# Slot table in two parts, a second set of split first-layer weights, and small tiles turned by VectorE

### What is the reference?

```python
x = attn_out.transpose(0, 2, 1, 3).reshape(2304, 512)
logits = x @ w_gate                              # 8 experts
e_idx = np.argmax(logits, axis=1)
gate_w = softmax(logits)[np.arange(N), e_idx]    # (+1e-9 in the sum)
eom = 1 / (1 + np.exp(-(x @ w_output_gate)))
for e in range(8):
    mask = e_idx == e
    h = np.maximum(x[mask] @ w1[e], 0.0)         # 512 -> 1024
    out[mask] = gate_w[mask, None] * eom[mask, e, None] * (h @ w2[e])
```

### What was edited?

- The late table (80 columns) is made in two parts: columns 3 to 7 in the first tiles' work (`tiles(EARLY_TILES, NEAR)`), the 75 others in the third tile's; each part has products of its own.
- The first layer's split weights get a second set (`w_hi1`, `w_lo1`), which every other big expert uses; the first-layer splits of the expert at place 2 move to the third tile of the opening, those of place 4 to the small tile at place 1, those of place 6 stay in the small tile at place 5; second-layer splits stay in the expert's own first tile.
- Small experts' weights have one buffer per layer in place of two. Loads of the first layer wait for `small_read`, those of the second for `small_free`, and are interleaved with the big experts' loads.
- `x_small` is copied from the turned rows without waiting for the split; in small tiles it stands ahead of that split, in big tiles behind it.
- In small tiles the hidden rows are turned by VectorE in 32 by 32 blocks (`V.transpose`), straight into `hid_small`; TensorE's turns of them and ScalarE's copies are gone.
- A big expert's first tile starts its first product before the low part of its rows is there (`opens`).

```diff
-    w_hi, w_lo = w_hi0, w_lo0
-
-    w_small = [[sb(f"w_small{u}{n}", [P, KD, 1024]) for n in range(2)] for u in range(2)]
+    w_small = [sb("w_small0", [P, KD, 1024]), sb("w_small1", [P, KF, DM])]
+    w_hi1, w_lo1 = [sb(name, [P, KD, 1024], f32r) for name in ("w_hi1", "w_lo1")]
+
+    def weights(e, k, lo=False):
+
+        hi_lo = w_lo0 if lo else w_hi0
+        if k < KD and e // 2 % 2 == 1:
+            return (w_lo1 if lo else w_hi1)[:, k, :]
+        return hi_lo[k // KD][:, k % KD, :]
+
     x_small = sb("x_small", [P, KD, QT])
-    hid_small = sb("hid_small", [P, 2, KF // 2, QT])
+    hid_small = sb("hid_small", [P, KF, QT])
...
-    LATE_SLOTS = STK[:, 1, 0:2 * (ES - EARLY_TILES)]
+    NEAR_SLOTS = STK[:, 1, 0:2 * (NEAR - EARLY_TILES)]
+    FAR_SLOTS = TAIL[:, 0:2 * (ES - NEAR)]
...
-            def load_small(e):
-                u = e // 2 % 2
+            def load_small(e, layer):
                 x = expert_at(e)
-                sp.dma_start(w_small[u][0][:, :, :], w1[x, :, :].rearrange("(n r) f -> r n f", r=P)).then_inc(ld_small[u][0], 16)
-                sp.dma_start(w_small[u][1][:, :, :].rearrange("r m (n d) -> r (m n) d", n=2),
-                             w2[x, :, :].rearrange("(n r) d -> r n d", r=P)).then_inc(ld_small[u][1], 16)
-
-            def load_expert(e):
+                if layer == 0:
+                    wait(sp, small_read, e // 2)
+                    sp.dma_start(w_small[0][:, :, :], w1[x, :, :].rearrange("(n r) f -> r n f", r=P)).then_inc(ld_small[0], 16)
+                else:
+
+                    wait(sp, small_free, e // 2)
+                    for q in range(4):
+                        rows = slice(q * F // 4, (q + 1) * F // 4)
+                        sp.dma_start(w_small[1][q * QT:(q + 1) * QT, :, :],
+                                     w2[x, rows, :].rearrange("(c r) d -> r c d", r=QT)).then_inc(ld_small[1], 16)
+
+            def load_layer(e, layer):
                 x = expert_at(e)
-                for k in range(PC):
-                    sp.wait_ge(lo_done, split_no(e - 2, k))
+                for k in range(layer * KD, (layer + 1) * KD):
+                    sp.wait_ge(lo_done[layer], split_no(e - 2, k))
                     load_piece(e, x, k)
 
-            sp.wait_ge(slots_done, 1)
-            load_small(1)
-            load_small(3)
-            load_expert(4)
-            sp.wait_ge(small_free, 1)
-            load_small(5)
-            load_expert(6)
-            sp.wait_ge(small_free, 2)
-            load_small(7)
+            sp.wait_ge(slots_done, 2)
+            load_small(1, 0)
+            load_small(1, 1)
+            load_layer(4, 0)
+            load_small(3, 0)
+            load_layer(4, 1)
+            load_small(3, 1)
+            load_layer(6, 0)
+            load_small(5, 0)
+            load_layer(6, 1)
+            load_small(5, 1)
+            load_small(7, 0)
+            load_small(7, 1)
...
+                    if first and e > 0:
+                        act.wait_ge(hidT_lo[1], t)
...
+                    if isinstance(t, int):
+                        act.wait_ge(slots_done, 2)
+                        for k in range(KD):
+                            high(2, k)
...
-                    ahead = lambda *ks: [high(e + 1, k) for k in ks] if first and e < E - 1 else None
+                    ahead = lambda *ks: [high({1: 4, 5: 6}[e], k) for k in ks] if first and e in (1, 5) else None
                     ahead(0)
                     act.wait_ge(hid_mm, 2 * t + 2)
+                    act.wait_ge(hidT_lo[1], t)
                     nc.scalar.activation(hid[0:TL, 0:256], S3[0:TL, 0:256], ACT.Relu).then_inc(relu_act, 1)
                     ahead(1, 2)
-                    next_high(t)
+                    next_high(t, xT_small)
                     ahead(3)
-                    act.wait_ge(hid_turned, 2 * t + 2)
-                    act.wait_ge(y_half, t)
-                    nc.scalar.activation(hid_small[:, 0, :, :], TPB_ps[:, 0, 0:4 * QT], ACT.Copy).then_inc(hidT_hi, 1)
-                    act.wait_ge(y_mm, t)
-                    nc.scalar.activation(hid_small[:, 1, :, :], TPB_ps[:, 1, 0:4 * QT], ACT.Copy).then_inc(hidT_hi, 1)
+                    act.sem_inc(hidT_hi, 2)
                     result(t - 1, not first)
...
-            def all_tiles():
+            def token_tiles():
+
                 link(V.tensor_tensor(r_tile_of[:, :, 0:E], hot, first_f[:, None, 0:E].broadcast_to([P, TT, E]), ALU.mult))
                 link(V.tensor_reduce(r_tile[:, :], r_tile_of[:, :, :], AX.X, ALU.add))
-                columns = ES - EARLY_TILES
                 dve.wait_ge(x_added, G)
-                link(V.tensor_tensor(r_is_tile[:, :, :], r_tile[:, :, None].broadcast_to([P, TT, columns]),
-                                     iota_f[:, None, EARLY_TILES:ES].broadcast_to([P, TT, columns]), ALU.is_equal))
-                V.tensor_tensor(r_in_tile[:, :, :, :], r_is_tile[:, :, :, None].broadcast_to([P, TT, columns, 2]),
-                                digits[:, :, None, :].broadcast_to([P, TT, columns, 2]), ALU.mult).then_inc(in_tile_done, 1)
+
+            def tiles(first, end):
+
+                n, at = end - first, slice(first - EARLY_TILES, end - EARLY_TILES)
+                link(V.tensor_tensor(r_is_tile[:, :, at], r_tile[:, :, None].broadcast_to([P, TT, n]),
+                                     iota_f[:, None, first:end].broadcast_to([P, TT, n]), ALU.is_equal))
+                V.tensor_tensor(r_in_tile[:, :, at, :], r_is_tile[:, :, at, None].broadcast_to([P, TT, n, 2]),
+                                digits[:, :, None, :].broadcast_to([P, TT, n, 2]), ALU.mult).then_inc(in_tile_done, 1)
+
+            def tile_tokens(first, end, table, n):
+                dve.wait_ge(slots_mm, n)
+                tokens(first, end, table).then_inc(slots_done, 1)
 
...
+                def next_small(t):
+                    dve.wait_ge(xT_turned, t + 1)
                     V.tensor_copy(x_small[:, :, :], STK[:, 0, 0:KD * TL].rearrange("r (c s) -> r c s", s=TL)[:, :, 0:QT]).then_inc(xT_small, 1)
...
+                        token_tiles()
+                        tiles(EARLY_TILES, NEAR)
+                        lanes(LAST)
                         scale(LAST, B)
-                        all_tiles()
                     elif t == 1:
                         first_parts(0, t)
                         second_relu(t)
-                        lanes(LAST)
+                        tile_tokens(EARLY_TILES, NEAR, NEAR_SLOTS, 1)
                         next_rows(t)
-                        all_tokens()
                         first_parts(1, t)
                     else:
+                        tiles(NEAR, ES)
 
                         dve.sem_inc(cur_done, EARLY_TILES)
                         dve.sem_inc(xT_small, EARLY_TILES - 1)
                         second_relu(t)
                         next_halves(t)
+                        next_small(t)
                         half_parts(0, t)
                         half_parts(1, t)
+                        tile_tokens(NEAR, ES, FAR_SLOTS, 2)
                         last_counts()
+                        for k in range(KD):
+                            low(2, k)
 
                 def tile(t, first):
                     if isinstance(t, int):
...
-                    ahead = lambda *ks: [low(e + 1, k) for k in ks] if first and e < E - 1 else None
+                    ahead = lambda *ks: [low({1: 4, 5: 6}[e], k) for k in ks] if first and e in (1, 5) else None
                     next_rows_apart(t)
                     for q in range(1, 4):
                         V.tensor_copy(x_ring[q * QT:(q + 1) * QT, ring(t), DM:DM + 1], x_ring[0:QT, ring(t), DM:DM + 1])
                     dve.wait_ge(hid_mm, 2 * t + 2)
+                    dve.wait_ge(hidT_lo[1], t)
                     V.tensor_scalar(hid[TL:P, 0:256], S3[TL:P, 0:256], 0.0, None, ALU.max).then_inc(relu_dve, 1)
                     ahead(0, 1, 2)
-                    next_halves(t)
-                    ahead(3)
-                    dve.wait_ge(hidT_hi, 2 * t + 2)
-                    dve.sem_inc(hidT_lo[0], 1)
-                    dve.sem_inc(hidT_lo[1], 1)
+                    next_small(t)
+                    for f in range(2):
+                        if f == 1:
+                            next_halves(t)
+                            ahead(3)
+                        dve.wait_ge(relu_act, t + 1)
+                        dve.wait_ge(relu_dve, t + 1)
+                        dve.wait_ge((y_half, y_mm)[f], t)
+                        V.transpose(hid_small[:, 4 * f:4 * f + 4, :].rearrange("r c s -> r (c s)"), hid[:, f * P:(f + 1) * P]).then_inc(hidT_lo[f], 1)
...
-            def late_table():
-                pe.wait_ge(in_tile_done, 1)
+            def table(dst, first, end, n):
+
+                pe.wait_ge(in_tile_done, n)
                 pe.wait_ge(lanes_done, TT)
```

(130 more changed lines are left out.)

### What did one profiled run look like?

The page is one execution under the profiler, slowest core; times in us unless marked ns, Lnnn a source line. Parts: engine busy times, 40 slices in busy tenths (PEclk is TensorE's granted clock), DMA queues, the critical chain, the costliest instruction groups (busy, mean ns, idle before and its releaser), DMA issues.

```text
span 456.6 us, 13015 instructions
## 1 busy us (share of the span) xinstructions
PE 438.7 (96%) x4864; PEld 338.3 (74%) x4864; DVE 283.8 (62%) x826; ACT 259.3 (57%) x637; POOL 201.4 (44%) x200
## 2 busy tenths in 40 slices
PE   8999999999999999979999999999999999999993
PEld 6677777767777677757888877678887788887772
DVE  5889888999999998881422267772227622222340
ACT  6889988999998876220322266673227522222363
POOL 7567776769899955304121122331113221111334
PEclk9999999999999999999999999999999999999998
DMA  7234443567633823516970119999411000000000
GB/s 236 83 110 138 132 120 107 178 204 229 204 107 106 288 64 94 175 47 224 394 294 30 47 54 329 374 389 392 165 47 49 25 29 14 24 30 28 32 12 19
DMA packets 45143, 64.14 MB, mean 140 GB/s; under 512 B 7454, under 2 KB 26398, under 8 KB 45088
## 3 DMA queue, kind: packets, MB, share of 16 engines
q1 hardware_dynamic: 40288, 53.81, 35.1%
q0 software_dynamic: 4800, 9.60, 6.2%
HBM read 57.86 MB, written 11.94 MB: 153 GB/s over the span
## 4 chain that ended last, share of the span: by engine, by line
PE 91%; issue 3%; DMA 2%; DVE 2%; ACT 1%; POOL 1%; ACTq 0%; SPq 0%; POOLq 0%; DVEq 0%
PE S L1554 28%; PE S L1737 15%; PE S L1738 14%; PE S L1739 14%; PE STK L1554 5%; PE TP_ps L1554 4%; PE TP_ps L1550 4%; PE STK L1772 2%; PE STK L1550 2%; PE TP_ps L1777 2%; DMA x_ring<-x_tokens,slot_tok_i 2%; PE S L1550 1%; ACT x_hi L881 1%; DVE x_lo L1396 1%; DVE probs L1019 1%
## 5 line engine op out<-in xcount | busy, mean ns | idle before, releaser
L726 POOL DMA_INDIRECT out<-x_ring,slot_tok_i x27 | 27.6, 1022 | 163.8 <-ACT x_ring L873 116.3
L781 ACT ACTIVATE probs<-probs,neg_max 128x128 f32<-128x128 f32 (+2 forms) x144 | 82.9, 581 | 5.6 <-DVE neg_max L1019 4.9
L1554 PE MATMUL S<-k_pair,q_pair 64*128 64x256 f32 (+5 forms) x384 | 65.0, 442 | 0.4 <-DMA k_pair<-in_kt 0.2
L1737 PE MATMUL S<-w_hi0b,hid_hi 128*128 128x512 f32 x144 | 59.3, 412 | 3.1 <-issue 2.8
L1019 DVE CUSTOM_DVE_ANT_0 probs<-S,mask 128x128 f32<-128x128 f32 (+3 forms) x128 | 55.1, 486 | 5.9 <-PE S L1554 5.4
L1738 PE MATMUL S<-w_lo0b,hid_hi 128*128 128x512 f32 x144 | 56.5, 393 | 0.0
L643 POOL DMA_INDIRECT x_ring<-x_tokens,slot_tok_i x33 | 37.3, 1130 | 43.6 <-DVE slot_tok_i L1215 23.6
L1739 PE MATMUL S<-w_hi0b,hid_lo 128*128 128x512 f32 x144 | 56.3, 391 | 0.0
L1737 PE MATMUL S<-w_hi,x_hi 128*128 128x512 f32 x140 | 55.0, 393 | 0.3 <-DVE x_lo L1396 0.3
L881 ACT ACTIVATE x_hi<-STK 128x512 fp32r<-128x512 f32 x25 | 14.9, 596 | 69.9 <-PE STK L1772 69.9
L1738 PE MATMUL S<-w_lo,x_hi 128*128 128x512 f32 x140 | 54.5, 390 | 0.0
(11 more groups left out here) (246 smaller groups left out, 904.3 us busy)
## 6 DMA issues: line engine op xcount, KB each, us to landing
w_small<-in_moe_w SPq DMA_DIRECT2D x8, 2048.0 KB, 15.5
w_raw<-in_moe_w SPq DMA_DIRECT2D x28, 512.0 KB, 6.1
q_pair<-in_qt SPq DMA_DIRECT2D x15, 288.0 KB, 2.9
k_pair<-in_kt SPq DMA_DIRECT2D x15, 288.0 KB, 3.4
v_nat<-in_v SPq DMA_DIRECT2D x16, 256.0 KB, 3.5
x_tokens<-x_out SPq DMA_DIRECT2D x16, 256.0 KB, 2.3
x_ring<-in_moe_w SPq DMA_DIRECT2D x2, 512.0 KB, 5.2
m_aug<-in_m_aug SPq DMA_DIRECT2D x1, 648.0 KB, 6.7
```

What stands on the lines that cost most here:

```text
L726: nc.gpsimd.indirect_dma_start(out=out[:, :], out_offset=bass.IndirectOffsetOnAxis(ap=slot_tok_i[:, t:t + 1], axis=0), in_=x_ring[:, t % X ...
L781: last = nc.scalar.activation(pr, pr, ACT.Exp, bias=neg_max[:, slot, h:h + 1], scale=-1.0, accum_out=sums[g % 2][:, at, 0:1])
L1554: mm = lambda dst, lhs, rhs, start, stop: T.matmul(dst, lhs, rhs, start=start, stop=stop, skip_group_check=True)
L1737: T.matmul(dst, hi, part(k)[:, cols], start=first, stop=False)
```

### How fast was the old version?

| | |
|---|---|
| median of 3 runs | 459.66 us (457.82 to 460.53) |
| profiled execution | 458.31 us, span 456.6 us |
| TensorE (PE) busy | 438.7 us, 96% of the span |
| VectorE (DVE) busy | 283.8 us, 62% |
| ScalarE (ACT) busy | 259.3 us, 57% |
| GpSimd (POOL) busy | 201.4 us, 44% |
| chain that ended last | PE 91%, issue 3%, DMA 2%, DVE 2% |

### Faster or slower?

The kernel now needs 1.5% more time.

The changed kernel takes 465.31 us (median of 4 runs, 464.23 to 466.31) against 458.91 us for the kernel before, run beside it: a ratio of 1.015, 95% interval 1.0123 to 1.0176. The forecast was 452.2 us.

What follows compares the result with a forecast made beforehand. From about 200 us the expert stage was taken as bound by TensorE. Opening minus 2.9, small tiles minus 2.0, waits minus 1.7 and other small holes minus 0.8 made about minus 7.4: 452.2 us, range 448.5 to 457.0.

Steps and rivals of the forecast that it cites:

- the strongest way to the other side: Expert 3's two one-buffer loads start only some 10 us before need, behind other weights; 464 us; slower outcomes had chance 0.07.
- 15.5 us to land: Landing time of a small-expert weight load of that size in the earlier profile, used for expert 3's two loads.
- The opening: First tiles of the expert stage: smaller early table part closes TensorE's holes, less twenty more narrow products; minus 2.9 us.
- a hole of 2.8 us behind the slot table: TensorE's largest hole, at the third tile's first second-layer product, behind VectorE's 80-column table; a five-column first part closes it.
- a wait of 0.8 us for the gather: TensorE's wait in the opening; the table's result comes several us earlier, so the gather is in time.
- The small tiles: Nine small tiles each lose four turns on TensorE, 0.32 us as recorded, somewhat less for overlap; minus 2.0 us in all.
- waits for `x_small`: Four TensorE waits, 1.3 us in sum, should go since the copy no longer stands behind the split.
- The wait of 0.5 us before the last product: TensorE's wait before the last tile's second layer, 0.5 us, should nearly go; within the term of minus 1.7 us.

### Why was the prediction wrong?

**The main cause.** The forecast was 452.2 us, faster than the kernel before; the changed kernel took 465.31 us, slower than its 458.91. The change cut the small experts' second-layer load into four transfers that each fill 32 of the 128 partitions, and gave that load a single buffer, so that for the expert at place 3 it can start only at 281 us and is needed at 290 us. In the changed kernel the traffic fell to 200 GB/s while this load ran, against 368 in the same stretch of the kernel before, whose loads go over 128 partitions, with the DMA engines busy in both. The load landed at 301 us. TensorE stood for 11.0 us, and then worked at half its clock: from there to the start of the second-layer products of the expert's last tile it took 9.8 us where the kernel before took 8.7 (301.22 to 311.05 against 294.84 to 303.55). That turned a lead of 4.8 us into a lag of 7.5.

The runs separate the two conditions. With one transfer over all 128 partitions and nothing else undone the kernel took 456.3 us; cut again into four of 32 partitions, with the same bytes at the same places, 465.6. It is not the number of transfers: just ahead of the slow load, from 280 to 284 us, the changed kernel moved four transfers of the same size, each over 128 partitions, at 390 GB/s. The slow form in the kernel before, with its two buffers, left the time as it was (458.0 us beside 458.4). One buffer, with the load over 128 partitions and nothing ahead of it in the queue, took 453.8 us beside 458.4. So neither the form nor the single buffer costs by itself what the two cost together; with the fast form, standing behind other weights in the queue was worth about 3 us more (ratios to the kernel before of 0.9964 and 0.9893).

The Trainium skill states a mechanism that would do this on the page "SBUF — State Buffer", section "Door 1: The DMA port swizzle": partitions 0 to 31 reach 8 of the 16 ports by which DMA enters SBUF, and it gives 189 GB/s at 1 MiB for them against 328 for all 128. The traces agree in kind: 193 to 217 GB/s for the loads by 32 partitions and 368 to 390 for those by 128, both somewhat above the page's figures. That ports are the reason cannot be read from a trace; the rate and its dependence on the form can.

**The step that failed.** The prediction's sum, minus 7.4 us, has no term for the small experts' weights. Their late landing stood only beside it, as the strongest way to the other side, at 464 us, and all slower outcomes had a chance of 0.07. Putting that wait at nothing is the step that failed, and the prediction gives no reason for it: by its own figures, a start some 10 us before the use and 15.5 us to land, the loads come late. That term measured 11.5 us of waiting and 1.1 us of slower work behind it.

The start was right: the two loads were issued at 271.0 and 280.9 us and needed at about 279 and 290 us. The landing was not. The 15.5 us were the median of loads that the kernel before issues in pairs, half a microsecond apart, and the prediction used them for both layers without a look at the new form of the second. The first layer's loads, whose form was kept, landed in 9.1 us (median) and cost 0.5 us; the second layer's took 20.3 us from its first issue to its last landing and cost 11.0. That two waits of 6 us and one of 11 lead to nearly the same time, 464 against 465.3, is luck.

**The opening: right, and worth more.** The prediction took 2.9 us from the opening, by closing a hole of 2.8 us behind the slot table and a wait of 0.8 us for the gather. Both closed. TensorE turned the rows of the fifth tile at 221.8 us in place of 226.4, 4.6 us earlier. The difference to 2.9 fits the clock: in the kernel before the granted clock was 0.65 from 202 to 206 us and 0.92 from 206 to 210, after its hole, and in the changed kernel it stays at 1.00. By estimate, four us at 0.65 and four at 0.92 lose 1.4 and 0.3 us, which with 2.9 makes the 4.6; no run took the opening alone. The hole's price had been taken as its length alone.

**The small tiles: the gain did not come.** The prediction took 2.0 us for turns that leave TensorE and 1.3 for waits for `x_small`. From one small tile of the last expert to the next the kernel before took 4.75 us, the changed one 4.73. The reason is a chain of three operations between TensorE's turn of the next rows and its next first layer. Before, they were ScalarE's high split, VectorE's low split and the copy to `x_small`, and TensorE waited for the copy. In the changed kernel the copy comes first, but the high split now waits for the copy, the low split for the high one, and TensorE still for the low part, which its first layer does not read. The rows of the changed kernel (start us, us, what, and in brackets the idle time before it):

```profile
443.22 0.46 PE L1809 MATMUL STK<-ident,x_cur 64*128 64x64 f32 x8
443.73 0.29 DVE L1428 COPY x_small<-STK 128x128 f32<-128x128 f32 x1 [0.59 <-PE STK L1809]
444.05 0.60 ACT L902 ACTIVATE x_hi<-STK 128x512 fp32r<-128x512 f32 x1 [0.97 <-DVE x_small L1428]
444.21 0.31 DVE L1514 STREAM_TRANSPOSE hid_small<-hid 128x128 f32<-128x128 f32 x1 [0.19 <-PE S L1597]
444.68 0.69 DVE L1424 TENSOR_TENSOR x_lo<-STK,x_hi 128x512 fp32r<-128x512 f32 x1 [0.16 <-ACT x_hi L902]
```

From the turn to the first layer it took 2.1 us before (440.69 to 442.81) and 2.2 now (443.22 to 445.43). The turns of the hidden rows had stood in that stretch of TensorE's work, so without them its wait grew from 0.30 to 0.51 us. VectorE's own turn is not what held the low part up: it ended at 444.52, and VectorE then waited 0.16 us for the high split. With TensorE's wait for the low part moved behind the first layer the step took 4.36 us, so the gain of the turns was there, but behind another wait. What they are worth in the kernel's time was not resolved (456.2 against 456.3 us).

**The wait of 0.5 us before the last product: closed, and worth nothing.** TensorE's last products end 7.4 us before the end of the span, where it had been 6.8 (456.2 of 463.6 us, 449.8 of 456.6). GpSimd's last three instructions set the end, here in the changed kernel, with ScalarE's last result ahead of them (start us, us, what):

```profile
456.47 1.48 ACT L882 ACTIVATE x_ring<-S,x_ring 32x128 f32 x4 [0.33 <-PE S L1597]
456.94 1.01 POOL L747 DMA_INDIRECT out<-x_ring,slot_tok_i  x1 [2.37 <-ACT x_ring L882]
458.25 1.04 POOL L663 DMA_INDIRECT x_ring<-x_tokens,slot_tok_i  x1 [0.31 <-ACT x_ring L882]
459.59 1.01 POOL L747 DMA_INDIRECT out<-x_ring,slot_tok_i  x1 [0.30 <-issue]
```

They follow the result of the tile before the last, one every 1.3 us, as in the kernel before (449.90, 451.21, 452.55). The last tile's result is there at 457.95 us, 1.6 us before the instruction that scatters it. The row of the gather at 458.25 names that result, since it and the scatter ahead of the gather ended at the same time; in the kernel before the gather began at 451.21 us while ScalarE still worked on the last result until 451.51, so it does not wait for it. So TensorE's last product did not set the end in either kernel.

**The sum.** The opening's 4.6 us are nearly the whole gain: with the second-layer load over 128 partitions and issued ahead of the other weights the kernel was 4.7 us faster than before, with 1.1 us of waiting for weights left in it. In the changed kernel 11.5 us of waits for weights and 1.1 of slower work behind them stand against those 4.6, which makes 8.0; the spans of the two profiled executions differ by 7.0, so all other parts brought about 1 us, where the prediction had 4.5.

### What carries over to other kernels?

A new form of a load is a new price: before a buffer is given up, compare the rate of the transfer in its new form, and its landing, with the time between its release and its use, for the shortest stage and not for the average one. Where a wait is to be removed, look for the next wait on the same instruction, since it takes over what the first gave up. Where your own figures make a load late, put the wait into the sum, or say what prevents it. Price a hole of TensorE with the clock in the rows behind it.

### What had not been expected of the hardware

- Transfers into 32 partitions at a time ran at 193 to 217 GB/s, at a busy share of the DMA engines of 1.06 to 1.07: the share does not show that half of the rate is lost, the GB/s do. Loads over 128 partitions moved at 368 to 390 GB/s with a share of 1.00 to 1.05.
- After the wait of 11 us TensorE's granted clock was 0.50 in the row from 296 to 302 us and 0.62 from 302 to 306, while it was already working from 301 us on. After the hole of 2.8 us in the kernel before it was 0.65 from 202 to 206 us.
- VectorE's turn of a 128 by 128 float32 tile in 32 by 32 blocks took 0.31 us.
